# Windowed attention scores in quadrants: half a tile of queries against the keys it can see

## The edit

Each score matmul of 128 queries is split into two of 64, `a = 0` and `a = 1`, which write the upper and the lower 64 partitions of the same bank. For groups from the third on, half `a` multiplies only columns `64 a` to `192 + 64 a` of the 256, the keys that its queries can see; the columns that it leaves unwritten hold what an earlier group left there, and the table gives them its huge number. In the first two groups all columns are written, so that every bank holds finite numbers. Halves and heads alternate, so four matmuls in a row use four different quadrants of the array, 64 rows by 64 columns each. The semaphore for VectorE is given by the last half of a round, per head as before. VectorE, ScalarE and GpSimd do the same work as before.

```diff
+        def seen(g, i, a):
+
+            lo, hi = (0, 2 * P) if g < 2 else (P // 2 * a, P + P // 2 + P // 2 * a)
+            return (max(lo, P) if i == 0 else lo), hi
+
...
                 for i in ROUNDS[r]:
-                    c0, off = P if i == 0 else 0, 256 * (i % 2)
-                    for h in range(2):
-                        rows = slice(D * h, D * h + D)
-                        last = mm(psum[:, score_bank(g, r, h), off + c0:off + 2 * P], qT[rows, two, P * i:P * i + P],
-                                  kT[rows, two, P * (i - 1) + c0:P * (i + 1)], start=True, stop=True)
-                        if i == ROUNDS[r][-1]:
-                            last.then_inc(s_done, 1)
+                    off = 256 * (i % 2)
+                    for a in range(2):
+                        c0, c1 = seen(g, i, a)
+                        for h in range(2):
+                            rows, half = slice(D * h, D * h + D), P // 2 * a
+                            last = mm(psum[half:half + P // 2, score_bank(g, r, h), off + c0:off + c1],
+                                      qT[rows, two, P * i + half:P * i + half + P // 2],
+                                      kT[rows, two, P * (i - 1) + c0:P * (i - 1) + c1], start=True, stop=True,
+                                      skip_group_check=True)
+                            if i == ROUNDS[r][-1] and a == 1:
+                                last.then_inc(s_done, 1)
```

## What the kernel has to compute

```python
# q, k, v: (4, 8, 576, 64)
scores = scale * np.matmul(q, k.transpose(0, 1, 3, 2))
rel = pos[:, None] - pos[None, :]
bias = slopes[:, None, None] * (-np.abs(rel).astype(np.float32))[None, :, :]
mask = (rel >= 0) & (rel < window)            # window = 128
scores = np.where(mask, scores + bias[None], -1000000000.0)
scores = scores - np.max(scores, axis=-1, keepdims=True)
attn = np.exp(scores)
attn = attn / (np.sum(attn, axis=-1, keepdims=True) + 1e-09)
return np.matmul(attn, v).astype(np.float32)
# then: logits = x @ phi, softmax over tokens and over slots, 8 experts (relu(x @ w1) @ w2), combine
# then: h = relu(x @ w_in); out = (h * h) @ w_out
```

## Where the time went without the edit

| | |
|---|---|
| measured time, median of 3 | 403.66 us (402.84 to 403.9) |
| the profiled execution | 402.96 us, span 401.1 us |
| granted TensorE clock | 1.00 |
| busy over the span | PE 97%, PEld 80%, DVE 71%, ACT 66%, POOL 24% |
| score matmuls (L1273), whole span | 256 instructions, 28.9 us busy, mean 364 ns |

### Profiler output for the unedited kernel

How to read it: one execution, slowest core, us unless ns; L and a number is a source line. 1 busy time by engine, 2 the same in 40 slices (tenths; PEclk the granted TensorE clock), 3 DMA queues, 4 the chain that set the end, 5 groups by cost and what they waited for, 6 DMA issues and landing times.

```text
span 401.1 us, 8879 instructions
## 1 busy us (share of the span) xinstructions
PE 388.1 (97%) x3316; PEld 320.5 (80%) x3316; DVE 283.7 (71%) x742; ACT 264.3 (66%) x609; POOL 97.9 (24%) x94
## 2 busy tenths in 40 slices
PE   7699999999999999999799999999999999999997
PEld 7578878787877654433478888889999999999996
DVE  5788888888882655023799994558786978777752
ACT  3989899898972422001785877858877767777720
POOL 4687786877661010000043000000000000000000
PEclk9999999999999999999999999999999999999999
DMA  6688998898598478999900101001010101001011
GB/s 189 173 287 275 261 306 242 284 284 269 177 290 289 140 281 328 397 389 386 379 11 1 54 0 52 2 0 54 0 55 2 54 0 52 0 0 52 2 52 54
DMA packets 50021, 61.39 MB, mean 153 GB/s; under 512 B 25536, under 2 KB 33728, under 8 KB 48320
## 3 DMA queue, kind: packets, MB, share of 16 engines
q1 hardware_dynamic: 49440, 60.37, 44.7%
q10 hardware_dynamic: 544, 0.52, 0.4%
HBM read 56.16 MB, written 4.72 MB: 152 GB/s over the span
## 4 chain that ended last, share of the span: by engine, by line
PE 84%; DVE 5%; ACT 4%; DMA 4%; issue 1%; POOL 1%; SPq 1%; POOLq 0%; DVEq 0%
PE psum L1599 9%; PE psum L1601 9%; PE psum L1600 9%; PE psum L1273 6%; PE psum L1317 6%; PE psum L1299 6%; PE psum L1573 4%; PE psum L1574 4%; PE psum L1575 4%; DMA win_sb<-in_moe_w_in 4%; PE psum L1474 3%; PE psum L1585 3%; PE psum L1232 2%; PE psum L1495 2%; PE psum L1385 2%; ACT probs L1006 2%
## 5 line engine op out<-in xcount | busy, mean ns | idle before, releaser
L899 DVE TENSOR_TENSOR step_lo<-step_raw,step_hi 128x896 fp32r<-128x896 f32 x48 | 50.2, 1088 | 25.5 <-ACT step_hi L1142 25.4
L1006 ACT ACTIVATE probs<-probs,row_min 128x256 f32<-128x256 f32 (+1 forms) x128 | 60.0, 471 | 12.1 <-DVE row_min L643 12.1
L585 POOL TENSOR_TENSOR probs<-probs,row_inv 128x1024 f32<-128x1024 f32 x31 | 59.1, 1928 | 23.5 <-DVE row_inv L694 23.5
L1599 PE MATMUL psum<-t_hi,step_hi 128*128 128x256 f32 x192 | 53.8, 280 | 0.1
L1601 PE MATMUL psum<-t_hi,step_lo 128*128 128x256 f32 x192 | 53.7, 280 | 0.0
L1600 PE MATMUL psum<-t_lo,step_hi 128*128 128x256 f32 x192 | 53.7, 280 | 0.0
L1142 ACT CAST step_hi<-step_raw 128x896 fp32r<-128x896 f32 x48 | 42.8, 944 | 7.0 <-DVE step_raw L912 6.7
L1154 ACT ACTIVATE step_raw<-psum 128x512 f32<-128x512 f32 x48 | 26.0, 595 | 28.8 <-PE psum L1585 24.9
L643 DVE CUSTOM_DVE_ANT_0 probs<-psum,rel 128x256 f32<-128x256 f32 (+1 forms) x128 | 42.0, 385 | 2.8 <-PE psum L1273 2.8
L1601 PE MATMUL psum<-wout_hi,step_lo 128*128 128x256 f32 x144 | 40.3, 280 | 0.0
L1600 PE MATMUL psum<-wout_lo,step_hi 128*128 128x256 f32 x144 | 40.3, 280 | 0.0
(11 more groups left out here) (184 smaller groups left out, 858.4 us busy)
## 6 DMA issues: line engine op xcount, KB each, us to landing
ring<-in_moe_w SPq DMA_DIRECT2D x16, 1024.0 KB, 5.9
ring<-in_moe_w SPq DMA_DIRECT2D x4, 2048.0 KB, 11.7
q_raw<-in_q SPq DMA_DIRECT2D x16, 256.0 KB, 3.0
v_in<-in_v SPq DMA_DIRECT2D x32, 128.0 KB, 2.6
ring_x<-in_moe_w SPq DMA_DIRECT2D x2, 2048.0 KB, 8.0
win_sb<-in_moe_w_in SPq DMA_DIRECT2D x4, 1024.0 KB, 12.6
wout_raw<-in_moe_w_out SPq DMA_DIRECT2D x4, 1024.0 KB, 14.5
out_x<-out_sb SPq DMA_DIRECT2D x8, 512.0 KB, 2.8
```

Source lines behind the costliest of these rows:

```text
L585: nc.gpsimd.tensor_tensor(probs[:, par, h, 0:4, :], probs[:, par, h, 0:4, :], row_inv[:, par, 4 * h:4 * h + 4].unsqueeze(2).to_broadcast([ ...
L899: nc.vector.tensor_tensor(step_lo[j][:, i, 1:8, :], step_raw[j][:, i, 1:8, :], step_hi[j][:, i, :, :].bitcast(F32), ALU.subtract).then_inc ...
L1006: nc.scalar.activation(t, t, ACT.Exp, bias=row_min[:, par, one:one + 1], scale=-1.0, accum_out=row_sum[:, par, one:one + 1]).then_inc(exp_ ...
L1599: mm(to, hi, w_hi, start=clears, stop=False, skip_group_check=True)
```

## Timing with the edit

The edit saved 1.2% of the run time.

The changed kernel took 400.0 us, median of 5 (397.8 to 401.3), against 403.74 us for the kernel before beside it; the ratio is 0.9884, 95% interval 0.9852 to 0.9917, which is 3.4 to 6.0 us less, so the kernel is faster, by 1.2 per cent, and clear of noise. The profiled execution took 398.79 us, with a span of 397.0 us.

What follows compares the result with a forecast made beforehand. TensorE was taken to bound attention. Scores 0.30 us shorter in each of 14 groups give 4.2 us, less 0.7 us that ScalarE may keep; the forecast was 400.2 us, between 398.0 and 404.0, with chance 0.72 for faster.

Steps and rivals of the forecast that it cites:

- attention is bound by TensorE: Attention stage, up to about 110 us: TensorE sets the pace, busy for 79.98 of 80 us, the chain of waits on it alone.
- main case on four together: Score matmuls: four quadrants run side by side as well as the two heads do now, 1.72 us becoming 1.35 us.
- The case of two at a time: Scores: quadrants run only two at a time, 2.7 us in 14 groups, about 17 us added, 421 us; chance of slower 0.16.
- 1.35 us by columns: A group's scores from the third group on: 704 columns a quadrant instead of 896 a head, 1.72 us becoming 1.35 us.
- doubled weight loads at 47 ns each: Scores: twice the weight loads at 47 ns each would make 1.50 us; 1.42 us counted, 0.30 us off each of 14 groups.
- ScalarE was close behind: Attention step: ScalarE needs 6.3 us of a period going from 7.05 to 6.75 us and may keep some gain; 0.7 us off.
- the stages behind shift whole: Stages after attention: they start from its end, their loads too, so they move earlier by the whole gain.
- The first two groups: Scores of the first two groups: they stream as many columns as before, so no saving was counted there.

## Looking back

### Why the prediction was right, and where its terms were off

The main cause of the measured gain is the columns that the score matmuls no longer multiply, in a stage that TensorE alone paces. With the halves kept but all 256 columns multiplied, the kernel took 403.32 us, ratio 1.0004 to the kernel before; with the columns left out, 400.0 us, ratio 0.9884. The scores of a group, in the chain of waits:

| | columns of the longest quadrant or head | scores, us | step, us |
|---|---|---|---|
| kernel before, whole tiles | 896 | 1.72 | 7.05 |
| halves, all columns | 896 | 1.67 | 7.01 |
| halves, 192 columns (the change) | 704 | 1.35 | 6.69 |
| halves, 128 columns (scores left out) | 512 | 1.03 | 6.59 |

**Who sets the pace.** That attention is bound by TensorE held: in the stretch from 20 to 100 us it was busy for 79.98 us before and after, and the step shrank by 0.36 us when the scores shrank by 0.37 us.

**How many quadrants run at a time.** The prediction put its main case on four together. A transpose of 128 columns stands in the chain with 0.11 us. At that rate the 5,376 instruction columns of a group's scores (two instructions each for 2 x 704 + 2 x 640 columns) would take 4.6 us one after the other, and they took 1.35 us, so 3.4 ran at a time; before it was 3,584 columns, 3.1 us against 1.72 us, 1.8 at a time. What each column adds says more: 192 columns less in the longest quadrant, 384 with the two instructions of a matmul, took away 0.32 us, which is 0.11 us for 128. So each quadrant streams as fast as a lone transpose, all four at once; the 3.4 comes of a fixed part of about 0.18 us and of two quadrants that have only 640 columns. The case of two at a time, with 2.7 us a group and 421 us in all, is ruled out. The Trainium skill, TensorEngine Tiling (Array Packing), Key Properties, has it that different tiles can load weights and multiply in parallel; this trace agrees, with the 1.35 us.

**What the scores take.** The prediction had 1.35 us by columns, then raised it to 1.42 us for the doubled weight loads at 47 ns each. That term was mis-sized, and its price was misread. The 47 ns were the time in which at least one of the output tail's loads ran, shared out over their number. That is no least distance between loads: in the chain of the kernel before the eight instructions of that same tail take 0.23 us, 29 ns each (first row below). The scores' loads, by the same measure, came to 34 ns each from 20 to 100 us in the changed kernel (second row, 12.9 us for 384), to 27 ns each with 128 columns a half (third row), and none showed in the chain:

```profile
66.29 0.23 PE psum L1323 x8
...
L1280 PEld LDWEIGHTS psum<-kT,qT 64*64 64x64 f32 x384 | 12.9, 133 | 2.0 <-issue 1.8 <-ACT qT L1029 0.2
...
L1282 PEld LDWEIGHTS psum<-kT,qT 64*64 64x64 f32 x402 | 10.8, 133 | 2.2 <-issue 2.0 <-ACT qT L1031 0.2
```

The saving was 0.37 us a group, not 0.30, over 14 groups 5.2 us, and the chain shows 4.99 us of it at the end of the outputs behind the last scores.

**ScalarE.** The prediction took 0.7 us off because ScalarE was close behind, with 6.3 us of work in a step of 6.75 us. It kept nothing: 75.69/80 x 6.69 = 6.3 us of work did fit in the step of 6.69 us. The limit is real but lies a little further on. With 128 columns a half, TensorE saved another 0.32 us in the scores and the step gained 0.1 us; the rest went into a wait for ScalarE's copy of transposed probabilities. Where it waited for the copy, the block of transposes started 0.15 us after the copy's end; it started 0.40 us after it in the kernel before and 0.18 us in the changed one. So the change has used nearly all of the margin, which the sum of ScalarE's work, 6.3 of 6.69 us, does not show.

**What reaches the end.** The prediction let the stages behind shift whole. They shifted by 4.67 us, not 4.99: the last group's values are queued behind 2 MB of expert weights and landed 9.2 us after issue. In the kernel before they landed some 0.5 us before TensorE needed them, but they move with the change by only 4.1 us, and TensorE, 5 us sooner, waits. With these values issued first, the way from the last scores to the last outputs was 13.53 instead of 13.86 us. From the last outputs to the end of the experts the lead stays: 174.11 - 169.52 = 4.59 us. In the profiled executions it then shrinks to 191.58 - 187.40 = 4.18 us over the load of `win_sb`, whose issue took 1.66 us in the kernel before and 2.32 us in the changed one:

```profile
175.12 1.66 SPq L522
...
191.58 1.06 PE psum L1539 x8
```

```profile
170.54 2.32 SPq L527
...
187.40 1.07 PE psum L1548 x8
```

The columns left out are not the cause: with all columns in halves the issue took 2.46 us. But all five profiled kernels with halves had 2.2 to 2.5 us, and the one trace with whole tiles 1.66 us. Whether the halves bring it or chance, these runs don't show.

**The sum.** 4.2 - 0.7 = 3.5 us were forecast; the medians differ by 3.7 us, the ratio says 4.7 us (3.4 to 6.0). Time and direction came out within the range. That the centre, 400.2 us, lies so near the measured 400.0 us is in part luck: two terms were too cautious, the weight loads by 1.0 us and ScalarE by 0.7 us, and against them stood what was left out, 0.33 us for the values and some 0.4 us at `win_sb`. The first two groups were taken to cost what they did before, and they did: 1.75 us after, 1.79 us before, for the first.

### What to carry to other kernels

Where a mask leaves part of a tile unseen, ask how fine a piece of the array can be addressed: with a contraction of 64, halves of a tile side by side cost nothing by themselves (1.67 against 1.72 us), and every column that a piece skips is saved, here 0.32 us for 192 columns of the longest quadrant. Before skipping more, look at the engine behind: ScalarE let through 0.36 of the first 0.37 us and 0.1 of the next 0.32 us. And when a bound stage gets shorter, look in its last step for a load queued behind a large one, and for how long before its use it lands; a small load in the wrong place took 0.33 of 4.99 us.

### What the runs showed of the hardware

- With halves in quadrants the scores took 1.67, 1.35 and 1.03 us for 896, 704 and 512 columns of the longest quadrant: 0.32 us for each 192 columns, and a fixed part of about 0.18 us. In proportion it would have been 0.98 us for the last.
- The order in which matmuls take the quadrants hardly matters: 1.42 us with four instructions in a row on one quadrant, 1.35 us with two. I had expected 1.8 us or more. Matmuls of different quadrants start out of the program's order: with four in a row, two instructions from behind the first eight had begun before the third one. The Trainium skill, TensorE: Matmul & The Clock Gate, Architectural detail: the array is 16× 32×32, not 1× 128×128, tells of a queue of 64 in which weight loads can be pulled ahead of matmuls in flight; no run here tells whether that is what keeps the quadrants full.
- In the one execution with the values issued first, the granted clock was 0.50, the lower level of 1.2 GHz, from 18.5 to 21.5 us, and 1.00, 2.4 GHz, behind it. TensorE had been busy for 1.47 of 3.3 us from 15 to 18.3 us, the same as in the changed kernel's profiled execution, which kept 1.00. At the third group's scores the execution was 1.84 us late; 0.71 us of that had come before its first scores, where six transposes took 1.23 us instead of 0.66 us and the profile lists 1.00.
- Of 23 executions of the kernel before and of the halves with all columns, side by side, the 16 with a mean granted clock of 0.999 or 1.000 took 402.6 to 404.0 us, and the 7 at 0.990 to 0.996 took 405.2 to 406.8 us.
